# Attention and two feed-forward layers: another order on GpSimd, another timetable for the weight slabs, local scores earlier

### What does this kernel compute?

```python
def _attn_ref(q, k, v):                        # (4, 8, 576, 64) each
    factor = 4; scale = 1.0 / np.sqrt(D)
    # sm_attn: softmax(scale * qq @ kk.T) @ vv
    q_d, k_d, v_d = means over 4 neighbouring rows of q, k, v
    out_up = np.repeat(sm_attn(q_d, k_d, v_d), factor, axis=2)
    mask = np.abs(pos[:, None] - pos[None, :]) < factor
    scores = np.where(mask, scale * q @ k.T, -1000000000.0)
    out_local = softmax(scores) @ v
    return out_up + out_local

def _moe_ref(x, w_in, w_out):                  # x (2304, 512), w_in (512, 2048)
    h = x @ w_in
    sp = np.where(h > 20.0, h, np.log1p(np.exp(np.minimum(h, 20.0))))
    g = h * np.tanh(sp)
    return g @ w_out

def _moe2_ref(x, modality_id, w_gate, modality_bias, w1, w2):
    logits = x @ w_gate + modality_bias[modality_id]
    e = argmax(logits); gate_w = softmax(logits)[e]     # 8 experts, one a token
    out = gate_w * (np.maximum(x @ w1[e], 0.0) @ w2[e])
```

### Which lines change?

On GpSimd each period normalises the local and the pooled probabilities first, and then sums the values and splits slabs. The 12 slabs kept from the attention are loaded in periods 2, 4, 6, 8, 10, 11, 12, 13, 13, 14, 14, 15, with four semaphores in place of two; the first 8 are split in the attention (high part one period after the load, low part two), the other 8 in block 0 of the FFN, their high parts at steps 0, 1, 3, 4, 5, 7, 9, 11 (before, four at steps 2, 5, 8, 11). TensorE forms the local scores of pair p+1 before the last values of pair p-1, and not at the start of the next period. ACT does the pooled exponential ahead of the last copy of transposed probabilities. The first loads are in another order and the small ones come in period 1.

```diff
@@ -234,7 +234,23 @@
 
         TURN_BANK, PT_BANK, POOL_BANK, LOC_BANK = 2, 3, 5, 6
         FIRST_TURN = ((5, 6, 7), (1, 2, 3))
-        SLAB_HI, SLAB_LO = 1, 2
+        LOAD_SLAB = (2, 4, 6, 8, 10, 11, 12, 13, 13, 14, 14, 15)
+        IN_ATT = 8
+        LATE_STEP = (0, 1, 3, 4, 5, 7, 9, 11)
+
+        def slabs_loaded(p):
+            return [j for j in range(NWA) if LOAD_SLAB[j] == p]
+
+        def slabs_hi(p):
+            return [j for j in range(IN_ATT) if LOAD_SLAB[j] + 1 == p]
+
+        def slabs_lo(p):
+            return [j for j in range(IN_ATT) if LOAD_SLAB[j] + 2 == p]
+
+        def slab_source(j, which):
+
+            return raw_part(j, which) if j < NWA else yrow[:, which, :]
+
         SPLIT_X = 14
 
         def turning(p):
@@ -250,7 +266,7 @@
         raw_in = [sem("q_in"), sem("k_in")]
         vwin_in = [sem("vwin_in0"), sem("vwin_in1")]
         vdraw_in = sem("vdraw_in")
-        wraw_in = [sem("wraw_in0"), sem("wraw_in1")]
+        wraw_in = [sem("wraw_in%d" % n) for n in range(4)]
         w_hi = sem("w_hi")
         w_lo = sem("w_lo")
         turned = sem("turned")
@@ -401,32 +417,35 @@
                 sp.dma_start(vdraw[:, :, :, :, :].rearrange("p h c r d -> p (h c) (r d)"), pooled_rows(p)
                              ).then_inc(vdraw_in, 16)
 
-            def load_slab(j, dst_in, dst_out, s):
-                sp.dma_start(dst_in.rearrange("p (kk n) -> p kk n", kk=NK), win_v[:, :, ds(j * P, P)]).then_inc(s, 16)
-                sp.dma_start(dst_out, w_out[ds(j * P, P), :]).then_inc(s, 16)
+            def load_slab(j):
+                s = wraw_in[j % 4]
+                sp.dma_start(slab_source(j, 0).rearrange("p (kk n) -> p kk n", kk=NK), win_v[:, :, ds(j * P, P)]
+                             ).then_inc(s, 16)
+                sp.dma_start(slab_source(j, 1), w_out[ds(j * P, P), :]).then_inc(s, 16)
 
             load_raw(0, 0)
             load_raw(0, 1)
+            load_raw(1, 0)
             load_pooled(0)
             load_windows(0)
-            load_small()
-            load_raw(1, 0)
             load_raw(1, 1)
             for p in range(NPAIR):
                 if p:
                     load_windows(p)
+                if p == 1:
+                    load_small()
                 if p + 1 < NPAIR:
                     load_pooled(p + 1)
-                if p < NWA:
-                    wait(sp, w_hi, p - 1)
-                    load_slab(p, raw_part(p, 0), raw_part(p, 1), wraw_in[p % 2])
+                for j in slabs_loaded(p):
+                    wait(sp, w_hi, j - 3)
+                    load_slab(j)
                 if p // 2 + 2 < NQUAD:
                     load_raw(p // 2 + 2, p % 2)
 
             sp.wait_ge(x_out, 3 * NPAIR)
             for j in range(NWA, NF):
                 sp.wait_ge(w_lo, j)
-                load_slab(j, yrow[:, 0, :], yrow[:, 1, :], wraw_in[j % 2])
+                load_slab(j)
 
             def store_rows(i):
                 sp.wait_ge(y_out, NS * i + NS)
@@ -508,8 +527,10 @@
                 for e in range(2):
                     if e:
 
-                        pool.wait_ge(vsum, p + 1)
-                        wait(pool, w_lo, min(p - SLAB_LO + 1, NWA))
+                        wait(pool, vsum, p)
+                        if p == SPLIT_X + 1:
+                            pool.wait_ge(x_lo, NK)
+                        wait(pool, w_lo, sum(len(slabs_lo(n)) for n in range(p)))
                     pr = slice(e * 2 * SUB, (e + 1) * 2 * SUB)
                     last = pool.tensor_tensor(
                         pwin[pr, p % 2, :, OFF[e]:OFF[e] + LW], ploc[pr, :, 0:LW],
@@ -523,18 +544,18 @@
                                    prec[:, p % 2, :].unsqueeze(2).to_broadcast([QB, NQB, SD]), ALU.mult
                                    ).then_inc(pool_normed, 1)
 
-            def split_lo(j, src_in, src_out):
+            def split_lo(j):
                 pool.wait_ge(w_hi, j + 1)
-                for which, src in enumerate((src_in, src_out)):
-                    last = pool.tensor_tensor(w_part(j, which, 1), src, w_part(j, which, 0).bitcast(F32), ALU.subtract)
+                for which in range(2):
+                    last = pool.tensor_tensor(w_part(j, which, 1), slab_source(j, which), w_part(j, which, 0).bitcast(F32), ALU.subtract)
                 last.then_inc(w_lo, 1)
 
             def period(p):
-                sum_v(p)
-                if 0 <= p - SLAB_LO < NWA:
-                    split_lo(p - SLAB_LO, raw_part(p - SLAB_LO, 0), raw_part(p - SLAB_LO, 1))
                 normalise_local(p)
                 normalise_pooled(p)
+                sum_v(p)
+                for j in slabs_lo(p):
+                    split_lo(j)
 
             def x_part_lo(i):
                 for kk in range(NK):
@@ -547,8 +568,8 @@
                 period(p)
                 if p == SPLIT_X:
                     x_part_lo(0)
-            for j in range(NWA, NF):
-                split_lo(j, yrow[:, 0, :], yrow[:, 1, :])
+            for j in range(IN_ATT, NF):
+                split_lo(j)
             with pool.Fori(1, NTB) as i:
                 x_part_lo(i)
 
@@ -664,10 +685,10 @@
                 wait(act, x_out, 3 * p - 3)
                 act.mul(od[:, p % 2, :], bank(POOL_BANK, SD), 1.0 / FACT).then_inc(od_out, 1)
 
-            def split_hi(j, src_in, src_out):
-                act.wait_ge(wraw_in[j % 2], 32 * (j // 2) + 32)
-                for which, src in enumerate((src_in, src_out)):
-                    last = act.copy(w_part(j, which, 0), src)
+            def split_hi(j):
+                act.wait_ge(wraw_in[j % 4], 32 * (j // 4) + 32)
+                for which in range(2):
+                    last = act.copy(w_part(j, which, 0), slab_source(j, which))
                 last.then_inc(w_hi, 1)
 
             def period(p):
@@ -686,12 +707,12 @@
                     copy_probT(p - 1, 2, KWIN, GRP * P)
                 if t:
                     turned_copy(*t, 2, TURN_BANK)
+                if p < NPAIR:
+                    exp_pooled(p)
                 if p:
                     copy_probT(p - 1, 3, KWIN, GRP * P)
-                if p < NPAIR:
-                    exp_pooled(p)
-                if 0 <= p - SLAB_HI < NWA:
-                    split_hi(p - SLAB_HI, raw_part(p - SLAB_HI, 0), raw_part(p - SLAB_HI, 1))
+                for j in slabs_hi(p):
+                    split_hi(j)
 
             for c in range(NCH):
                 turned_copy(0, 0, c, FIRST_TURN[0][c])
@@ -740,11 +761,8 @@
                     act.activation(Rb[:, par, :], Rb[:, par, :], ACT.Exp, scale=-1.0).then_inc(r_done, 1)
                     if j == 1 and not first_block:
                         y_evac(i - 1)
-                    if first_block and j % 3 == 2 and NWA + j // 3 < NF:
-                        late_slab_hi(NWA + j // 3)
-
-            def late_slab_hi(j):
-                split_hi(j, yrow[:, 0, :], yrow[:, 1, :])
+                    if first_block and j in LATE_STEP:
+                        split_hi(IN_ATT + LATE_STEP.index(j))
 
             def g_part_hi(c, par):
                 act.wait_ge(g_done, c + 1)
@@ -966,10 +984,10 @@
                 if p < NPAIR:
                     sum_pooled(p)
                     invert_pooled(p)
+                if t:
+                    pool_turned(*t, 2)
                 if p:
                     add_up(p - 1, 1, LOC_BANK, 0, 0, GRP)
-                if t:
-                    pool_turned(*t, 2)
                 if p:
                     add_up(p - 1, 2, LOC_BANK + 1, 0, GRP, GRP)
 
@@ -1342,14 +1360,14 @@
 
             def period(p):
                 t = turning(p) if p < NPAIR else None
-                if p < NPAIR:
-                    local_scores(p)
                 if p:
                     turn_pooled(p - 1, 0)
                     turn_pooled(p - 1, 1)
+                if p == 0:
+                    pooled_scores(p)
                 if t:
                     next_turn(*t, 0)
-                if p < NPAIR:
+                if 0 < p < NPAIR:
                     pooled_scores(p)
                 if t:
                     next_turn(*t, 1)
@@ -1361,6 +1379,11 @@
                 if p:
                     turn_local(p - 1, 1)
                     times_v_local(p - 1, 0)
+                if p + 1 < NPAIR:
+                    if p == 1:
+                        pe.wait_ge(later_clear, 2)
+                    local_scores(p + 1)
+                if p:
                     times_v_local(p - 1, 1)
 
             def ffn_in(i, j):
@@ -1391,9 +1414,8 @@
                     turn(0, is_k, c, FIRST_TURN[is_k][c])
             pe.wait_ge(masked, 3)
             pe.wait_ge(const_done, 11)
+            local_scores(0)
             for p in range(NPAIR):
-                if p == 2:
-                    pe.wait_ge(later_clear, 2)
                 period(p)
             pe.wait_ge(loc_shifted, NPAIR)
             ffn_in(0, 0)
```

### What did one profiled run look like?

The page is one execution under the profiler, slowest core; times in us unless marked ns, Lnnn a source line. Parts: engine busy times, 40 slices in busy tenths (PEclk is TensorE's granted clock), DMA queues, the critical chain, the costliest instruction groups (busy, mean ns, idle before and its releaser), DMA issues.

```text
span 876.7 us, 15753 instructions
## 1 busy us (share of the span) xinstructions
PE 817.0 (93%) x5245; PEld 709.2 (81%) x5246; DVE 438.0 (50%) x898; ACT 382.7 (44%) x751; POOL 190.7 (22%) x208
## 2 busy tenths in 40 slices
PE   4888887899999999999999999997899999999994
PEld 3777776789899889989989988985678888888883
DVE  5677766476565555555556546587541111111110
ACT  2657756455544553453454445571242222222221
POOL 3558777421200100020020020002211111111110
PEclk9969988999999999999999999998899999999998
DMA  9988997111010000000000001220521111111110
GB/s 145 194 157 181 181 189 109 53 30 43 1 37 1 1 36 0 0 36 0 0 0 36 0 0 59 74 97 36 180 85 36 48 36 48 39 43 44 40 36 15
DMA packets 87664, 51.43 MB, mean 59 GB/s; under 512 B 63937, under 2 KB 76737, under 8 KB 87617
## 3 DMA queue, kind: packets, MB, share of 16 engines
q1 hardware_dynamic: 84496, 40.87, 22.3%
q0 software_dynamic: 3120, 9.96, 3.4%
HBM read 41.38 MB, written 9.70 MB: 58 GB/s over the span
## 4 chain that ended last, share of the span: by engine, by line
PE 78%; POOL 5%; SPq 4%; DVE 4%; DMA 3%; issue 3%; ACT 2%; DVEq 0%; POOLq 0%; ACTq 0%
PE ps L1417 8%; PE ps L1527 8%; PE ps L1529 8%; PE ps L1528 8%; PE ps L1418 7%; PE ps L1419 7%; PE ps L1380 7%; PE ps L1385 7%; PE ps L1379 7%; SPq L389 2%; DMA vdraw<-in_v_dram 2%; PE ps L1550 2%; PE ps L1434 1%; PE ps L1261 1%; POOL WA L529 1%
## 5 line engine op out<-in xcount | busy, mean ns | idle before, releaser
L729 ACT ACTIVATE Eb<-ps 128x384 f32<-128x384 f32 x96 | 47.2, 492 | 141.5 <-PE ps L1385 141.4
L1040 DVE TENSOR_SCALAR Tb<-Eb 128x384 f32<-128x384 f32 x96 | 35.4, 369 | 131.6 <-ACT Eb L729 131.6
L1379 PE MATMUL ps<-xh,WA 128*128 128x384 f32 x288 | 97.0, 337 | 0.8 <-DVE xT L944 0.8
L1380 PE MATMUL ps<-xh,WA 128*128 128x384 f32 x288 | 97.7, 339 | 0.0
L1417 PE MATMUL ps<-WA,gh 128*128 128x512 f32 x216 | 86.8, 402 | 1.3 <-DVE gl L991 1.3
L542 POOL TENSOR_TENSOR xl<-xT,xh 128x384 fp32r<-128x384 f32 x24 | 26.7, 1145 | 280.4 <-ACT xh L701 280.4
L1419 PE MATMUL ps<-WA,gl 128*128 128x512 f32 x216 | 85.4, 395 | 0.0
L1418 PE MATMUL ps<-WA,gh 128*128 128x512 f32 x216 | 85.2, 394 | 0.0
L738 ACT ACTIVATE Rb<-Tb 128x384 f32<-128x384 f32 x96 | 50.5, 526 | 60.9 <-DVE Tb L1042 60.9
L1222 DVE TENSOR_TENSOR hTl<-ps,hTh 128x1024 fp32r<-128x1024 f32 x19 | 23.3, 1225 | 96.5 <-ACT hTh L792 96.5
L1050 DVE TENSOR_TENSOR Eb<-Eb,Rb 128x384 f32<-128x384 f32 x96 | 53.7, 560 | 32.6 <-ACT Rb L740 32.6
(11 more groups left out here) (229 smaller groups left out, 1784.3 us busy)
## 6 DMA issues: line engine op xcount, KB each, us to landing
wsraw<-in_moe_w_dram SPq DMA_DIRECT2D x32, 256.0 KB, 3.7
qraw<-in_q_dram SPq DMA_DIRECT2D x32, 144.0 KB, 4.6
kraw<-in_k_dram SPq DMA_DIRECT2D x32, 144.0 KB, 4.6
vdraw<-in_v_dram SPq DMA_DIRECT2D x16, 288.0 KB
y_rows<-yrow SPq DMA_DIRECT2D x6, 768.0 KB, 3.6
vwin<-in_v_dram SPq DMA_DIRECT2D x32, 122.5 KB
Wraw<-in_moe_w_in_dram SPq DMA_DIRECT2D x12, 256.0 KB, 4.7
Wraw<-in_moe_w_out_dram SPq DMA_DIRECT2D x12, 256.0 KB, 6.2
```

Source lines behind the costliest of these rows:

```text
L1379: pe.matmul(dst, hi, xh[:, kk, :], start=(kk == 0), stop=False)
L1380: pe.matmul(dst, lo, xh[:, kk, :], start=False, stop=False)
```

### How long did it take before?

| what | before |
|---|---|
| median of 3 runs | 879.81 us (878.04 to 882.57) |
| the profiled execution: its time, its span | 878.46 us, 876.7 us |
| mean granted TensorE clock | 0.972 |
| TensorE matmul busy | 817.0 us (93%) |
| VectorE, ScalarE, GpSimd busy | 438.0, 382.7, 190.7 us |
| read from HBM, written | 41.38 MB, 9.70 MB |

### Faster or slower?

Change in run time: +2.7%.

The changed kernel takes 903.47 us (median of 4 runs, 901.96 to 903.77), the kernel before 880.11 us beside it: a ratio of 1.027, 95% interval 1.0236 to 1.0304. It is 23 us slower.

The account below looks back on a forecast made before the run. The prediction took the FFN as bound by TensorE and the attention by a chain of waits with a DMA system at its limit behind it. Sum: 879.8 - 15 (attention) + 2.5 (block 0) = 867 us, range 857 to 877 us.

Parts of the forecast that it names:

- Takes 4.5 us of GpSimd work out of the path to the normalised probabilities.: Attention, GpSimd: sums of values (1.27 and 0.73 us) and the slab's low part (2.47) no longer precede the normalisations.
- Brings the DMA below what TensorE needs: Attention: 7.8 us of DMA with a slab every second period; periods fall from 9.34 to about 8.2 us, gaining 15 us.
- the forecast's 7.8 us a period: Attention, DMA: loading time per period at 185 GB/s with a slab in every second period, against 9.2 us.
- Block 0 loses 2 to 3 us.: FFN's block 0: eight slab splits, four through one buffer, two where the pipeline fills, cost 2 to 3 us.
- 8.4 us, two steps: FFN's block 0: time for each slab through one buffer: high part 1.1, low part 2.5, load about 4.5 us.
- The other side: Late sums delay value loads, attention gains nothing, eight splits stall block 0 some 5 us: 885 us; slower by over 0.5%: 0.07.
- The FFN is bound by TensorE and passes on what reaches it.: FFN: TensorE busy 14.00 of 14 us once block 0 runs, so attention's saving reaches the end, less block 0's loss.

### Why was the prediction wrong?

The forecast was 867 us, faster; the kernel took 903.5 us. The main cause of the slowdown is a closed loop through one buffer. With GpSimd summing the values behind its normalisations, the single buffer of loaded values comes free late; SyncE stands at the next load of values, and the loads of queries and keys wait behind it in program order, until TensorE has nothing to turn. TensorE's waits for queries rose from 3.3 to 18.0 us and the attention ended 14.3 us later. With a second buffer for the values, and nothing else of the orders changed, the kernel took 879.7 us and the attention ended at 164.8 instead of 186.2 us. The rest of the loss, 11.7 us, falls in the FFN's head: the time from the attention's last sum to step 12 of the FFN's first block, in which the slabs left over from the attention are split.

Point by point:

- **"Takes 4.5 us of GpSimd work out of the path to the normalised probabilities."** This is the step that failed. The chain of waits of the kernel before did run through the sums and the slab's low part, but the sum has a second reader: SyncE, which waits for it before the next load of values. The forecast followed what waits for the normalisation, and put what waits for the sum at nothing in its sum. With the new GpSimd order alone the kernel before took 890.2 us instead of 879.8. And the path was not worth its length. The changed kernel with the old GpSimd order took 881.2 us, and with the new order and the second buffer 879.7 us: TensorE's waits for the normalised pooled probabilities were 15.4 us in the one and 3.9 us in the other, and no time was gained by that.
- **"Brings the DMA below what TensorE needs", periods of 8.2 us, 15 us gained.** The direction was right; the size was not, and the DMA was not brought down. Loading slabs in every second period alone ended the attention 5.6 us earlier, and 7.8 us earlier with the score order and the first loads of the change (GpSimd's order put back), about half; each is one execution, and such ends move by several us. With GpSimd's order put back, periods were about 8.9 us. The DMA share was 1.04 from 28 to 98 us and 1.07 from there to 154 us, where before it was 0.93 and 0.99. The same 12 slabs are still loaded in the attention, eight of them in its last six periods, and the forecast's 7.8 us a period holds only while one comes in every second.
- **Block 0 loses 2 to 3 us.** Its head lost 11.7 us (9.2 us with the timetable alone). Of the 11.7 us, 5.5 are waits of TensorE. The split at the very first step, 1.1 us on ScalarE and 1.7 us by which two VectorE operations took longer beside GpSimd's part, made one wait 2.6 us longer. The other, new wait, 2.9 us, comes with the late load of slab 12 and its split. The forecast had given such a load and its splits 8.4 us, two steps; the first had one step of 4.2 us, since its load waited for the slab before it. The other 6.1 us are TensorE's clock, which fell to 0.50 behind each of the two waits; the forecast had no term for it. Splitting later and loading slab 12 earlier gave 7.7 us back, 2.5 of waits and some 5 of clock.
- **The other side.** The loop was named there, as late sums that "release the next load of values so late that the attention gains nothing", with 885 us, and all slower outcomes had a chance of 7%. The loads that stand behind that one in SyncE's order were missed, and they make most of the difference between gaining nothing and losing 14 us: with queries and keys issued ahead of the held load, the kernel took 889.7 us, and its attention ended at 173.5 us (in an execution 4 us faster than the median), against 171.9 before and 186.2 after the change.
- **The FFN is bound by TensorE and passes on what reaches it.** Right: from step 12 of block 0 to the end every kernel took 648 to 651 us.

The sum as measured, in the two profiled executions: 14.3 (attention) + 11.7 (FFN's head) - 0.7 (the rest) = 25.3 us, the difference of their spans (902.0 and 876.7 us).

Whatever of the change is sound is small. The timetable with later splits, with the loop opened, is worth 6 us: 873.8 us, ratio 0.9932, with the second buffer.

What stays open: why the attention, with nothing in it changed, ended 7 us later in one execution than in another; and how much of its loss is the clock there, which from 28 to 154 us was 0.89 before, 0.86 after, and 0.95 with GpSimd's order put back.

### What carries over to other kernels?

Before moving an instruction later on its engine, list everything that waits for its semaphore, and above all a queue that issues loads in program order: a held load holds all behind it, so the price is set by the loads behind, not by the one that was held. Where such a load goes into a single buffer, its release is part of every period; look for a closed chain from the release to the load to the work that precedes the next release. And work that is free beside a busy TensorE isn't free in the first steps of a pipeline, where only one chain runs: there a wait costs its length, and here up to as much again in the clock behind it (5.5 us of waits, 6.1 us of clock).

### What did the runs show of the hardware?

GpSimd's subtraction, two instructions of 128x512 elements in 2.60 us, lengthened VectorE's `tensor_scalar` from 0.35 to 1.14 us and its `scalar_tensor_tensor` with two SBUF inputs from 0.56 to 1.50 us, while a `tensor_tensor` behind the split took its usual 0.55 us.

The same wait does not always lower TensorE's clock. In the changed kernel a wait of 2.9 us in the FFN's first block, at the load and split of slab 12, was followed by a granted clock of 0.50; with queries and keys issued first the same wait left it at 1.00.

TensorE's clock also fell without a long stop. In the kernel with the second buffer no wait of TensorE between 110 and 145 us was longer than 1.8 us, and yet (time, busy time and instructions of PE, PEld, DVE, ACT, POOL, granted clock, DMA share, GB/s):

```profile
112.00:116.00 4.00, 4.00 (x52) 3.19 (x50) 3.26 (x9) 3.22 (x9) 3.94 (x5) 1.00 1.16 200
116.00:120.00 4.00, 2.43 (x59) 2.05 (x59) 2.81 (x7) 2.25 (x5) 3.59 (x4) 1.00 1.25 156
120.00:124.00 4.00, 2.49 (x16) 1.91 (x18) 2.01 (x4) 2.40 (x5) 0.00 (x0) 0.76 1.07 218
124.00:128.00 4.00, 4.00 (x33) 3.32 (x31) 1.67 (x5) 2.12 (x5) 1.60 (x2) 0.50 1.22 137
128.00:132.00 4.00, 4.00 (x66) 3.45 (x63) 1.97 (x4) 1.88 (x4) 2.74 (x3) 0.50 0.66 155
```

In two stretches it was busy 2.43 and 2.49 of 4 us; in the second of them the clock fell, and for the next eight us it was 0.50, 1.2 GHz, though TensorE was busy all the time. It was busy for longer with the same work: the six transposes of a pair's pooled probabilities took 0.69 us at 117.8 us, and 1.18 us at 131.9 us.
